# Two buffers for gathered rows, a new order at the beginning and around the first tiles, and the output stage in the same block

### Which function is being tuned?

```python
# attention: q, k, v (4, 8, 576, 64), f (4, 8, 576)
cum = np.cumsum(np.log(np.clip(f, 0.0001, 1.0)), axis=-1)
scores = scale * q @ k.T + cum[:, :, :, None] - cum[:, :, None, :]   # causal
x = softmax(scores) @ v                                              # then (2304, 512)
# experts: 8 of 512 -> 1024 -> 512
logits = xn @ en.T / tau            # xn, en: rows of x and of the embedding, normed
expert_idx = np.argmax(logits, axis=1)
gate_w = softmax(logits)[arange, expert_idx]
for e in range(8):
    out[mask] = gate_w[mask, None] * (np.maximum(x[mask] @ w1[e], 0.0) @ w2[e])
# output layer, 512 -> 768 -> 512
h = np.maximum(np.maximum(x @ w1, x @ w2), x @ w3)
return h @ w_out
```

### What was edited?

At the beginning the clipping of f comes ahead of nine of the ten memsets on VectorE, and on ScalarE the logarithm and the square of the embedding come ahead of the first head's `split_q`. `rows` has two buffers (the second lends its space to the squares before), the first tiles' gathers index with a column of `token_at` directly, the second tile is gathered right after the first, and `x_low` comes ahead of the gather in GpSimd's order. In the routing VectorE does the norm ahead of the four `piece_low`. The loops over tiles take two tiles a turn. The last tile's `h_low` is VectorE's. The output stage's programs are appended to those of the first block, with waits on the last tile's copies in place of the end of a block.

```diff
 def build(...)
+        d.rows_loaded = [sem(f"rows_loaded{i}") for i in range(2)]
-        d.rows = keep("rows", [P, d.DM])
+        d.rows = keep("rows", [P, 2, d.DM])
...
-        output(nc, d, sem)
+        finish = output(nc, d, sem)
+        with nc.Block() as block:
+            @block.sync
+            def _(sp):
+                attend.sync(sp)
+                route.sync(sp)
+                expert.sync(sp)
+                finish.sync(sp)
...
 attention, vector:
             nc.vector.memset(zeros[:, :], 0.0).then_inc(zeros_ready, 1)
+            dve.wait_ge(f_loaded, 16)
+            nc.vector.tensor_scalar(logf[:, :], logf[:, :], 0.0001, 1.0, ALU.max, ALU.min).then_inc(clip_done, 1)
             nc.vector.memset(en_pairs[:, :, :], 0.0).then_inc(zeros_ready, 1)
...
             nc.vector.memset(qa[D:D + 2, :, :].bitcast(F32), 1.0).then_inc(zeros_ready, 1)
-            dve.wait_ge(f_loaded, 16)
-            nc.vector.tensor_scalar(logf[:, :], logf[:, :], 0.0001, 1.0, ALU.max, ALU.min).then_inc(clip_done, 1)
             dve.wait_ge(log_done, 1)
 attention, scalar:
-            split_q(0, 0, 1)
             act.wait_ge(clip_done, 1)
             nc.scalar.activation(logf[:, :], logf[:, :], ACT.Ln).then_inc(log_done, 1)
             act.wait_ge(emb_loaded, 32)
             nc.scalar.activation(junk[0:E, :], emb_sb[:, :], ACT.Square, accum_out=en1[:, 0:1]
                                  ).then_inc(square_done, 1)
+            split_q(0, 0, 1)
             act.wait_ge(square_done, 1)
 routing, gpsimd:
-            nc.gpsimd.tensor_copy(d.token_now[:, :], d.token_at[:, 0:1]).then_inc(d.now_ready, 1)
-            pool.wait_ge(d.now_ready, 1)
-            gather_rows(nc, d)
+            gather_rows(nc, d, d.token_at[:, 0:1], 0)
+            pool.wait_ge(d.squared, d.NH - d.HB + d.NB + 1)
+            gather_rows(nc, d, d.token_at[:, 1:2], 1)
 routing, vector:
-            dve.wait_ge(d.pieces_split, d.QW)
-            for q in range(d.QW):
-                dve.wait_ge(d.pieces_high, d.QW + q + 1)
-                piece_low(nc.vector, d, q, *expert_piece(d, 0, 1, q))
             dve.wait_ge(norm_done, 1)
...
             nc.vector.tensor_tensor(shift[:, :, :], shift[:, :, :], row(norm[:, :], E), ALU.mult
                                     ).then_inc(shifted, 1)
+            dve.wait_ge(d.pieces_split, d.QW)
+            for q in range(d.QW):
+                dve.wait_ge(d.pieces_high, d.QW + q + 1)
+                piece_low(nc.vector, d, q, *expert_piece(d, 0, 1, q))
 experts, vector (at the end):
+            for i in range(2):
+                dve.wait_ge(h_whole, 2 * (NT - 1) + i + 1)
+                dve.wait_ge(down_done, NT)
+                half = slice(i * KF // 2, (i + 1) * KF // 2)
+                nc.vector.tensor_tensor(hl[:, half, :], hT[:, half, :], hh[:, half, :].bitcast(F32),
+                                        ALU.subtract).then_inc(h_lo, 1)
 experts, gpsimd:
-            def gather(t):
-                pool.wait_ge(d.rows_loaded, t * 16)
-                pool.wait_ge(xT_done, t)
-                nc.gpsimd.tensor_copy(d.token_now[:, :], d.token_at[:, ds(t, 1)]).then_inc(d.now_ready, 1)
-                pool.wait_ge(d.now_ready, t + 1)
-                hold(pool, pool_passed)
-                gather_rows(nc, d)
+            def gather(t, p, landed):
+                pool.wait_ge(xT_done, t - 1)
+                if isinstance(t, int):
+                    gather_rows(nc, d, d.token_at[:, t:t + 1], p)
+                else:
+                    pool.wait_ge(d.rows_loaded[1 - p], landed * 16)
+                    nc.gpsimd.tensor_copy(d.token_now[:, :], d.token_at[:, ds(t, 1)]).then_inc(d.now_ready, 1)
+                    pool.wait_ge(d.now_ready, t - 4)
+                    hold(pool, pool_passed)
+                    gather_rows(nc, d, d.token_now[:, :], p)
...
-            gather(1)
             x_low(0)
-            gather(2)
+            gather(2, 0, None)
             x_low(1)
+            gather(3, 1, None)
             h_low(0)
-            gather(3)
             x_low(2)
+            gather(4, 0, None)
             h_low(1)
-            with pool.Fori(2, NT - 2) as t:
-                gather(t + 2)
-                x_low(t + 1)
-                h_low(t)
+            with pool.Fori(1, NT // 2 - 1) as i:
+                for p in range(2):
+                    t = i * 2 + p
+                    x_low(t + 1)
+                    gather(t + 3, 1 - p, i + 2)
+                    h_low(t)
+            for t in range(NT - 3, NT - 1):
                 x_low(t + 1)
                 h_low(t)
-            x_low(NT - 1)
-            h_low(NT - 2)
-            h_low(NT - 1)
 experts, tensor:
-            with pe.Fori(2, NT - 1) as t:
-                up(t)
-                turn(t + 1)
-                down(t - 1)
-                h_turn(t)
+            with pe.Fori(1, NT // 2) as i:
+                for p in range(2):
+                    t = i * 2 + p
+                    up(t)
+                    turn(t + 1, 1 - p, i + p)
+                    down(t - 1)
+                    h_turn(t)
 output (the programs are returned; gpsimd and tensor have new waits):
+        def gpsimd(pool):
+            pool.wait_ge(d.down_done, d.NT + 1)
...
+            pe.wait_ge(d.x_whole, d.NT)
+            pe.wait_ge(d.h_whole, 2 * d.NT)
+            for i in range(G):
+                turn(0, 0, i)
+            pe.wait_ge(d.y_copied, d.NT)
+            groups(pe, step)
```

More of the change, by code:

```diff
@@ L92, in build @@
         d.y_stored = sem("y_stored")
+        d.x_whole, d.h_whole, d.down_done, d.y_copied = sem("m_x_whole"), sem("m_h_whole"), sem("down_done"), sem("y_copied")
         d.x_done, d.squared, d.const_ready = sem("x_done"), sem("squared"), sem("const_ready")
@@ L95, in build @@
         d.onehot_ready, d.now_ready = sem("onehot_ready"), sem("now_ready")
-        d.x_stored, d.tails_moved, d.rows_loaded = sem("x_stored"), sem("tails_moved"), sem("rows_loaded")
+        d.x_stored, d.tails_moved = sem("x_stored"), sem("tails_moved")
+        d.rows_loaded = [sem(f"rows_loaded{i}") for i in range(2)]
         d.token_at = keep("token_at", [P, d.NT], U32)
-        d.rows = keep("rows", [P, d.DM])
+        d.rows = keep("rows", [P, 2, d.DM])
         d.token_now = keep("token_now", [P, 1], U32)
@@ L142, in build, with _ @@
             expert = experts(nc, d, sem)
[L143 to L172, removed]
-        output(nc, d, sem)
+        finish = output(nc, d, sem)
[6 more added lines that the diff above has]
+                finish.sync(sp)
+            @block.gpsimd
+            def _(pool):
+                attend.gpsimd(pool)
+                route.gpsimd(pool)
+                expert.gpsimd(pool)
+                finish.gpsimd(pool)
+            @block.vector
+            def _(dve):
+                attend.vector(dve)
+                route.vector(dve)
+                expert.vector(dve)
+                finish.vector(dve)
+            @block.scalar
+            def _(act):
+                attend.scalar(act)
+                route.scalar(act)
+                expert.scalar(act)
+                finish.scalar(act)
+            @block.tensor
+            def _(pe):
+                attend.tensor(pe)
+                route.tensor(pe)
+                expert.tensor(pe)
+                finish.tensor(pe)
 def load_piece(eng, d, source, q):
@@ L248, in attention @@
         emb_n = sb("emb_n", [E, DM])
-        junk = sb("square_junk", [P, DM])
+        junk = d.rows[:, 1, :]
         tau_sb = sb("tau_sb", [E, 1])
@@ L795, in attention, with gather_rows @@
         return Programs(sync, gpsimd, vector, scalar, tensor)
-def gather_rows(nc, d):
-    nc.gpsimd.indirect_dma_start(d.rows[:, :], None, d.x_dram,
-                                 bass.IndirectOffsetOnAxis(ap=d.token_now[:, :], axis=0)).then_inc(d.rows_loaded, 16)
+def gather_rows(nc, d, tokens, p):
+    nc.gpsimd.indirect_dma_start(d.rows[:, p, :], None, d.x_dram,
+                                 bass.IndirectOffsetOnAxis(ap=tokens, axis=0)).then_inc(d.rows_loaded[p], 16)
 def sum_logits(nc, d, first, last, heads):
@@ L1074, in experts @@
     FH = F1 // FW
-    xT_done, x_hi, x_whole, x_lo = sem("m_xT_done"), sem("m_x_hi"), sem("m_x_whole"), sem("m_x_lo")
+    xT_done, x_hi, x_whole, x_lo = sem("m_xT_done"), sem("m_x_hi"), d.x_whole, sem("m_x_lo")
     up_done, relu_done, hT_done = sem("up_done"), sem("relu_done"), sem("hT_done")
-    h_hi, h_whole, h_lo = sem("m_h_hi"), sem("m_h_whole"), sem("m_h_lo")
-    down_done, y_copied, y_stored = sem("down_done"), sem("y_copied"), d.y_stored
+    h_hi, h_whole, h_lo = sem("m_h_hi"), d.h_whole, sem("m_h_lo")
+    down_done, y_copied, y_stored = d.down_done, d.y_copied, d.y_stored
     pool_passed = sem("m_pool_passed")
@@ L1271, in expert, with turn @@
                 return pe.value_load(d.tile_expert[0:1, ds(t, 1)], min_val=0, max_val=E - 1)
-            def turn(t):
-                pe.wait_ge(d.rows_loaded, t * 16 + 16)
```

(152 more changed lines are left out.)

134 lines of the change are left out of this document (removed).

### What did one profiled run look like?

How to read it: one execution, slowest core, us unless ns; L and a number is a source line. 1 busy time by engine, 2 the same in 40 slices (tenths; PEclk the granted TensorE clock), 3 DMA queues, 4 the chain that set the end, 5 groups by cost and what they waited for, 6 DMA issues and landing times. The chain is left out here.

```text
span 932.9 us, 17687 instructions
## 1 busy us (share of the span) xinstructions
PE 874.7 (94%) x5202; PEld 777.1 (83%) x5203; DVE 433.5 (46%) x924; ACT 362.7 (39%) x701; POOL 267.4 (29%) x266
## 2 busy tenths in 40 slices
PE   3999999999955999999999999969999999999997
PEld 2888888888844788888888888769999999999996
DVE  5676767676679482663889100016322221313120
ACT  3555666666672333433334443314221211212111
POOL 3322222222253554544666434331001010000000
PEclk9999999999986999999999999979999999999999
DMA  5644454546545453643666211034101010000001
GB/s 139 180 109 121 120 143 125 143 119 176 172 148 174 153 186 107 202 137 129 216 220 206 104 45 45 24 113 127 55 23 34 35 34 34 1 35 1 34 1 34
DMA packets 51135, 98.08 MB, mean 105 GB/s; under 512 B 24024, under 2 KB 24024, under 8 KB 51104
## 3 DMA queue, kind: packets, MB, share of 16 engines
q1 hardware_dynamic: 44064, 79.83, 28.9%
q0 software_dynamic: 3440, 11.27, 3.8%
q10 hardware_dynamic: 3600, 6.56, 1.9%
HBM read 79.67 MB, written 17.97 MB: 105 GB/s over the span
## 5 line engine op out<-in xcount | busy, mean ns | idle before, releaser
L745 PE MATMUL psO<-v_sb,pT 128*128 128x73 f32 (+1 forms) x960 | 120.8, 262 | 3.7 <-DVE pT L521 2.4
L745 PEld LDWEIGHTS psO<-v_sb,pT 128*128 128x128 f32 (+1 forms) x960 | 105.3, 175 | 18.4 <-issue 14.4
L1187 POOL TENSOR_TENSOR m_h_low<-hT,m_h_high 128x512 fp32r<-128x512 f32 x50 | 79.4, 1606 | 103.8 <-ACT hT L1237 103.8
L1288 PE MATMUL m_psH<-wexp,m_x_high 128*128 x400 | 104.7, 405 | 2.4 <-ACT m_x_high L1225 2.4
L839 DVE TENSOR_TENSOR wexp<-raw,wexp 128x1024 fp32r<-128x1024 f32 x60 | 97.8, 1634 | 1.9
L1288 PE MATMUL m_psY<-wexp,m_h_high 128*128 x400 | 97.5, 396 | 1.2 <-ACT m_h_high L1236 1.2
L1539 PE MATMUL o_psU<-x_high,wb_high 128*128 128x384 f32 x288 | 97.5, 338 | 0.0
L1541 PE MATMUL o_psU<-x_high,wb_low 128*128 128x384 f32 x288 | 96.3, 334 | 0.0
L1540 PE MATMUL o_psU<-x_low,wb_high 128*128 128x384 f32 x288 | 96.2, 334 | 0.0
L617 ACT ACTIVATE prob<-negs,rowmin 128x128 f32<-128x128 f32 (+4 forms) x160 | 92.1, 596 | 8.8 <-DVE rowmin L497 8.0
L1288 PEld LDWEIGHTS m_psH<-wexp,m_x_high 128*128 128x128 f32 x400 | 75.4, 193 | 17.9 <-issue 3.0
(11 more groups left out here) (179 smaller groups left out, 1588.3 us busy)
## 6 DMA issues: line engine op xcount, KB each, us to landing
raw<-in_w SPq DMA_DIRECT2D x64, 512.0 KB, 4.9
qk_raw<-in_qk SPq DMA_DIRECT2D x64, 288.0 KB, 4.2
ys_dram<-y ACTq DMA_DIRECT2D x25, 256.0 KB, 2.0
vT_sb<-in_vT SPq DMA_DIRECT2D x16, 288.0 KB, 2.9
raw<-in_wf SPq DMA_DIRECT2D x6, 768.0 KB, 4.4
v_sb<-in_v SPq DMA_DIRECT2D x32, 128.0 KB, 2.5
x_dram<-xall SPq DMA_DIRECT2D x16, 256.0 KB, 3.5
out_rows_dram<-out_rows SPq DMA_DIRECT2D x16, 256.0 KB, 2.0
```

The source lines that it names most:

```text
L745: last = nc.tensor.matmul(psO[0:m, p, u * W:(u + 1) * W], pT[u][:, j * m:(j + 1) * m], v_sb[:, p, j, :], start=(j == 0), stop=(j == u))
L1187: nc.gpsimd.tensor_tensor(hl[:, half, :], hT[:, half, :], hh[:, half, :].bitcast(F32), ALU.subtract).then_inc(h_lo, 1)
L1288: return nc.tensor.matmul(out, rows[:, c, :], cols, start=start, stop=stop)
```

### How long did it take before?

| what | before |
|---|---|
| time, median of 3 executions | 935.57 us (934.61 to 935.97) |
| the profiled execution | 935.02 us, its span 932.9 us |
| TensorE matmul busy | 874.7 us (94%) |
| VectorE / ScalarE / GpSimd busy | 433.5 / 362.7 / 267.4 us |
| mean granted TensorE clock | 0.976 of full speed |

### What did the forecast say?

The prediction took TensorE, busy for 94% of the span, to set the end, so gains are its removed idle time and the slow clock after it. Start 3 + first tiles 5 + border 9 = 17 us off, giving 918.5 us, range 913 to 925.

### What happened to the run time?

The edit saved 1.5% of the run time.

The changed kernel takes 921.2 us (median of 4, 919.25 to 921.56) against 935.09 us for the kernel before, measured beside it: ratio 0.9847, 95% interval 0.983 to 0.9865, so 13.9 us faster. The profiled execution took 921.56 us with a span of 919.7 us, 13.2 us less than before; TensorE is busy for 872.5 us (95%) and the mean granted clock is 0.981.

A forecast was written before the change was run, and what follows sets the result against it.

The forecast's parts named there:

- Start: Before the first scores: clip and logarithm first, so the memsets hold the scan at about 6 us, not 9.19; some 3 us off.
- First tiles: Tiles 0 and 1 after the routing: earlier norm, no index copy, no wait for low rows, less slow clock; together 5 us.
- tile 0's first product: Tile 0: norm ahead of the piece splits removes 1.5 us, the first gather without index copy 0.6 more.
- the 1.90 us wait: Second tile's low rows: the wait goes since the gather no longer stands before it, with about 1 us of slower clock.
- Border: Between the tiles and the output stage: the wait for the second block and most slow clock go; together about 9 us.
- The 5.66 us wait: Border: TensorE stands still until the second block starts; with one block the gathers are done earlier and it goes.
- the 3.5 us of clock and slow turns: Border, behind the wait: most of 3.3 us lost to a 0.67 clock and of the slowed first turns returns, 3.5 us.
- Tile loop: The looped tiles: hardly any TensorE waits, so the second buffer and the pairs of tiles give nothing.

### Why was the prediction right?

Forecast were 918.5 us (913 to 925) and 17 us gained; measured were 921.2 us and 13.9 us. The main cause is as forecast: TensorE sets the end, and the change takes away three stretches in which it stood still or ran slowly behind a wait, at the start (2.89 us), around the first tiles (4.73 us) and at the border to the output stage (7.43 us). With the old order at the start put back the kernel took 923.3 us, with the old order around the first tiles 922.15 us and with the old border 927.58 us, against 921.2 us. Only the border's interval, as a ratio to the kernel before, lies clear of the changed kernel's (0.9906 to 0.9946 against 0.983 to 0.9865); the other two overlap with it. By these medians the three add up to 9.4 us of the 13.9; in the traces they cost 2.77, 3.11 and 6.57 us at their places, 12.5 us together. Why the medians show less was not looked into.

- **Start, forecast 3 us.** The logarithm no longer waits behind the load of q and k, their split and a table load of 1.28 us, and the memsets hold the scan at 6.09 us, as forecast (about 6). The first scores start at 12.41 us instead of 15.30, and 2.65 us of these 2.89 are left when the routing starts. That attention loses nothing of the gain is argued: from the first scores to the routing it took 255.6 to 259.0 us in eight executions, a spread larger than the gain.
- **First tiles, forecast 5 us.** 4.73 us were gained, close to the forecast, but not all by the steps that it named. The waits went as forecast: 1.89 us up to tile 0's first product (forecast 2.1), and 1.97 us ahead of tile 1's low products, where the wait had been 1.90 us. The clock gave more behind that wait, 1.75 us (forecast about 1), and took 0.88 us back in tile 0, where the granted clock was 0.50 from 292 to 294 us. That the two come to 0.87 us together, close to the 1 us, is luck. The forecast put the end of the 1.90 us wait down to GpSimd's order; no run separates the order from the second buffer, which let the gathers go out early.
- **Border, forecast 9 us.** This is the term that was sized too large: 7.43 us. The 5.66 us wait went, as forecast. Of the 3.5 us of clock and slow turns that were to come back with it, about 1.8 us did: TensorE still waits 1.67 and 1.50 us for the low parts of the first rows, and the granted clock was 0.50 again from 605 to 608 us. These waits do not bring the low clock every time. In two other executions with the same border and the same waits (one with the old order at the start, one with the old order around the first tiles) the clock stayed at 1.00, and the border took 19.24 and 19.22 us instead of 20.72; against the kernel before, with 28.15 us, that is 8.9 us, nearly the forecast. The wait's cause was also only half told. Giving the output stage its own block again cost 2.05 us, issuing the gathers late again cost 2.22 us, and both together 6.57 us: then the block ended only after the gathers just issued had landed. So either part alone already gains 4.4 to 4.5 us of these 6.57 (one block, or gathers issued 12.2 us ahead of the last low product instead of 0.8), and the other adds 2.1 to 2.2.
- **Tile loop, forecast nothing.** It gained 0.01 us over 22 tiles: two buffers and pairs of tiles move nothing where TensorE had no wait.
- **Not forecast: the end.** The last group gave back 1.62 us. Its 1.87 us wait is the same in both traces; before, the clock stayed at 1.00 behind it, after, it fell to 0.50. Added up, 2.65 + 4.73 + 0.01 + 7.43 - 1.62 = 13.2 us, the difference of the spans.

The dips are not steady. In the seven profiled executions without filling, the clock fell behind the wait at the end (1.86 or 1.87 us) in five, and not in the kernel before nor with the first tiles' order put back. So the two dips, 1.5 us at the border and 1.6 us at the end, are most of the 3.8 us by which the trace's gain of 13.2 us falls short of 17, and they come and go between executions; why is not shown. The Trainium skill ("TensorE: Matmul & The Clock Gate", What's actually happening) says of a kernel's first products that the activity window behind the clock is free-running, so that the moment at which the clock changes depends on where in it the work lands; that the same waits passed with and without a dip agrees with this, but no run here varies that moment alone. The granted clock went between 0.50 and 1.00 of full speed, and the Trainium skill states the same two levels there (1.2 and 2.4 GHz). Filling the waits with transposes gave an execution without dips and 918.33 us, but with an interval too wide to credit the filling.

### What carries over to other kernels?

Follow TensorE's idle stretches one by one and add to each only the waits that disappear. Count the slow clock behind a wait as an uncertain gain while other waits remain beside it: here the same waits of 1.5 to 1.9 us were followed by it in some executions and not in others. Where a block ends, look for transfers that GpSimd issued shortly before: issue them early or let the programs run on in one block. A second buffer gives nothing in a loop whose rows show no wait for the first. When a part of a change is put back, look whether another part still has its use: here the old order of the first gathers left the second buffer without one, so the two could not be told apart.

### What did the runs show of the hardware that was not expected?

- With three gathers of GpSimd just issued, the end of a block came only after they had landed (TensorE idle for 5.82 us, and for 5.66 us in the kernel before); with the gathers long landed and a store that ScalarE had just issued, it came while the store was still moving (idle for 1.64 us). These are the three kernels with a block end at the border; the mechanism was not looked into.
- The clock can fall some microseconds after TensorE stops, and then stay low while TensorE is fully busy. With both parts of the border put back, the last product ended at 597.33 us, and the clock was 1.00 until 601 us and 0.50 from 602; in the changed kernel it fell near 605 us, after waits of 1.67 and 1.50 us, and the products up to 608 us ran at 0.50.
